# The denominator by one VectorE operation, the routing's small arithmetic on VectorE in another order, and the first loads split

## What was changed

In the third stage the denominator, without its 1, becomes one VectorE operation; ScalarE's logarithm adds the 1 as its bias, and the first Newton step adds it in its constant. GpSimd's two operations go. In the routing the products of the tile one-hots with the token numbers, and GpSimd's splits of the first expert's weights, are done by VectorE; the tables of units and loads are computed before the first split. GpSimd asks for the second gather before its products with the gate. The mask is loaded in three parts, the constants last. The diff, without the declarations of semaphores:

```diff
@@ -467,15 +467,18 @@
         traffic(0, 0)
         sp.dma_start(mask[:, 0:1, :], masks[:, 0:1, :]).then_inc(mask_in[0], 16)
         traffic(0, 1)
-        sp.dma_start(mask[:, 1:BPS, :], masks[:, 1:BPS, :]).then_inc(mask_in[1], 16)
-        sp.dma_start(cst[:, :], consts).then_inc(consts_in, 16)
+        sp.dma_start(mask[:, 1:3, :], masks[:, 1:3, :]).then_inc(mask_in[1], 16)
+        traffic(0, 2)
+        sp.dma_start(mask[:, 3:BPS, :], masks[:, 3:BPS, :]).then_inc(mask_in[2], 16)
+        traffic(0, 3)
         sp.dma_start(wg[:, :, :], w_gate.rearrange("(c p) e -> p c e", p=P)).then_inc(wg_in, 16)
         sp.dma_start(mid[:, :, :], modality_id.rearrange("(i p) w -> p i w", p=QB)).then_inc(small_in, 16)
         sp.dma_start(mbias[:, :, :], modality_bias.rearrange("(o m) e -> o m e", o=1).to_broadcast([QB, 2, E])).then_inc(small_in, 16)
         sp.dma_start(coef[:, 0:4], a.rearrange("(o m) -> o m", o=1).to_broadcast([P, 4])).then_inc(small_in, 16)
         sp.dma_start(coef[:, 4:6], b.rearrange("(o m) -> o m", o=1).to_broadcast([P, 2])).then_inc(small_in, 16)
-        for j in range(2, BPS):
+        for j in range(4, BPS):
             traffic(0, j)
+        sp.dma_start(cst[:, :], consts).then_inc(consts_in, 16)
         with sp.Fori(1, BATCH) as bi:
             for j in range(BPS):
                 traffic(bi, j)
@@ -614,17 +617,6 @@
 
         nc.gpsimd.memset(xg[:, :], 0.0).then_inc(xg_zero, 1)
 
-        def split_first(kind_hi, kind_lo, which, c):
-            pool.wait_ge(w_rounded[which], c + 1)
-            cut = (c * WSPLIT, (c + 1) * WSPLIT)
-            nc.gpsimd.tensor_tensor(ring(ring_of, 0, kind_lo, *cut), ring(raw_of, 0, kind_lo, *cut),
-                                    ring(ring_of, 0, kind_hi, *cut).bitcast(F32), ALU.subtract).then_inc(w_split[which], 1)
-
-        split_first(W1_HI, W1_LO, 0, 0)
-        pool.wait_ge(tile_hot_done, 1)
-        for v in range(2):
-            nc.gpsimd.tensor_tensor(tile_tok[:, :, v, :], tile_hot[:, :, :], in_tiles(tok_parts[:, v, :]), ALU.mult).then_inc(tile_tok_done, 1)
-
 
         for s in range(2):
             pool.wait_ge(x_stored[s], 16 * NB // 2)
@@ -657,14 +649,12 @@
             scatter(u - 3)
 
         gather(0)
-
+        pool.wait_ge(xT_done, 1)
+        gather(1)
+        pool.wait_ge(tile_hot_done, 1)
         for v in range(3):
             last = nc.gpsimd.tensor_tensor(tile_gate[:, :, v, :], tile_hot[:, :, :], in_tiles(gate_parts[:, v, :]), ALU.mult)
         last.then_inc(gate_hot_done, 1)
-        pool.wait_ge(xT_done, 1)
-        gather(1)
-        for c in range(DC * F // WSPLIT):
-            split_first(W2_HI, W2_LO, 1, c)
         pool.wait_ge(xT_done, 2)
         gather(2)
         tiles = filled_tiles(pool)
@@ -685,30 +675,12 @@
             pool.wait_ge(win_tail_split, 1)
             nc.gpsimd.tensor_tensor(win_tail_lo[:, :, :], win_tail_raw[:, :, :], win_tail_hi[:, :, :].bitcast(F32), ALU.subtract).then_inc(win_tail_split, 1)
 
-        ahead = 4
         split_wout(0)
         scatter(last_tile(pool))
-        for f in range(1, ahead):
+        for f in range(1, FD):
             split_wout(f)
-
-
-        def denominator(n, s):
-            pool.wait_ge(sq_out, n + 1)
-            settle(pool)
-            nc.gpsimd.tensor_scalar(den[:, s, :], den[:, s, :], coef[:, 7:8], 1.0, ALU.mult, ALU.add).then_inc(sq1_done, 1)
-            pool.wait_ge(sq1_done, n + 1)
-            pool.wait_ge(lin_out, n + 1)
-            nc.gpsimd.tensor_tensor(den[:, s, :], den[:, s, :], lin[:, s, :], ALU.add).then_inc(den_done, 1)
-
-        for f in range(FD):
-            denominator(f, f % SLOTS)
-            if f + ahead < FD:
-                split_wout(f + ahead)
-            if f == FD // 2:
+            if f == FD // 2 + 1:
                 split_win_tail()
-        with pool.Fori(FD // SLOTS, NG * FD // SLOTS) as r:
-            for s in range(SLOTS):
-                denominator(r * SLOTS + s, s)
 
 
     @block.scalar
@@ -849,14 +821,14 @@
             act.wait_ge(up_done, n + 1)
             if not isinstance(n, int) or n >= SLOTS:
                 act.wait_ge(lo_out, n - SLOTS + 1)
-            nc.scalar.activation(den[:, s, :], bank, ACT.Square).then_inc(sq_out, 1)
+            nc.scalar.activation(den[:, s, :], bank, ACT.Square)
             nc.scalar.activation(num[:, s, :], bank, ACT.Identity, bias=coef[:, 2:3], scale=coef[:, 3:4])
             nc.scalar.activation(lin[:, s, :], bank, ACT.Abs, scale=coef[:, 4:5]).then_inc(lin_out, 1)
 
         def reciprocal_guess(n, f):
             s = f % SLOTS
             act.wait_ge(den_done, n + 1)
-            nc.scalar.activation(lin[:, s, :], den[:, s, :], ACT.Ln).then_inc(ln_done, 1)
+            nc.scalar.activation(lin[:, s, :], den[:, s, :], ACT.Ln, bias=1.0).then_inc(ln_done, 1)
             act.wait_ge(ln_done, n + 1)
             nc.scalar.activation(lin[:, s, :], lin[:, s, :], ACT.Exp, scale=-1.0).then_inc(rec_out, 1)
 
@@ -925,8 +897,8 @@
             dve.wait_ge(s_done, 2 * n + half + 1)
             if from_block(n, 1):
                 dve.wait_ge(exp_done, 2 * n + half - 1)
-            if not from_block(n, 2):
-                dve.wait_ge(mask_in[n], 16)
+            if not from_block(n, 4) and n != 2:
+                dve.wait_ge(mask_in[min(n, 2)], 16)
 
             V.tensor_tensor(masked[:, half, :, :], ps[0:QB, PS0 + half, :].rearrange("p (h k) -> p h k", h=HH),
                             mask[:, bass.ds(n & (BPS - 1), 1), :].to_broadcast([QB, HH, KEYS]), ALU.add).then_inc(mask_added, 1)
@@ -1050,6 +1022,9 @@
         shape = [QB, NB, TCOLS]
         V.tensor_tensor(tile_hot[:, :, :], const("iota_tile", QB).rearrange("p (o t) -> p o t", o=1).to_broadcast(shape),
                         by_token(pos_f[:, 0, :], shape), ALU.is_equal).then_inc(tile_hot_done, 1)
+        dve.wait_ge(tile_hot_done, 1)
+        for v in range(2):
+            V.tensor_tensor(tile_tok[:, :, v, :], tile_hot[:, :, :], by_token(tok_parts[:, v, :], shape), ALU.mult).then_inc(tile_tok_done, 1)
         quarter = NB // 4
         slots = [QB, quarter, P]
         for n in range(4):
@@ -1110,10 +1085,6 @@
             V.tensor_scalar(y_sb[:, :], ps[:, CY, :], gate_tab[:, bass.ds(u, 1)], None, ALU.mult).then_inc(y_out, 1)
 
         dve.wait_ge(tables_done, 1)
-        dve.wait_ge(w_split[0], 1)
-        split_weights(0, 0, 0, 1)
-        xT_lo_evac(0)
-
         shape = [1, TCOLS, E]
         link(V.tensor_tensor(cmp_u[:, :, :], row(tend[0:1, :], shape, False), row(const("iota_tile", 1), shape, True), ALU.is_le))
         link(V.tensor_reduce(e_of[:, :], cmp_u[:, :, :], AX.X, ALU.add))
@@ -1130,11 +1101,8 @@
         link(V.tensor_tensor(cmp_f[:, :, :], row(k_of[:, :], shape, False), row(e_load[:, :], shape, True), ALU.is_lt))
         link(V.tensor_reduce(free_at[:, :], cmp_f[:, :, :], AX.X, ALU.add))
         V.tensor_copy(load_tab[:, 1, :], free_at[:, :]).then_inc(load_tab_done, 1)
-        dve.wait_ge(load_tab_done, 1)
-        n_used = used_experts(dve)
-        with dve.If(n_used > 1):
-            split_weights(1, 1, 0)
-        xT_lo_evac(1)
+        split_weights(0, 0, 0)
+        xT_lo_evac(0)
 
         shape = [1, E, TCOLS]
         link(V.tensor_tensor(cmp_f[:, :, :], row(k_of[:, :], shape, False), row(const("iota_e", 1), shape, True), ALU.is_lt))
@@ -1150,6 +1118,12 @@
         link(V.tensor_tensor(cmp_u[:, :, :], cmp_u[:, :, :], row(split_load[:, :], shape, False), ALU.mult))
         link(V.tensor_reduce(split_f[:, :], cmp_u[:, :, :], AX.X, ALU.add))
         V.tensor_copy(split_tab[:, :], split_f[:, :]).then_inc(split_tab_done, 1)
+        dve.wait_ge(load_tab_done, 1)
+        n_used = used_experts(dve)
+        with dve.If(n_used > 1):
+            split_weights(1, 1, 0)
+        xT_lo_evac(1)
+        split_weights(0, 0, 1)
         dve.wait_ge(gate_sorted, 1)
         gates = ps[:, 6, 0:3 * TCOLS].rearrange("p (v t) -> p v t", v=3)
         link(V.tensor_copy(gate_sum[:, :], gates[:, 0, :]))
@@ -1166,7 +1140,6 @@
             with dve.If(n > 0):
                 split_weights(n, half, 0)
             if isinstance(u, int):
-                dve.wait_ge(w_split[1], DC * F // WSPLIT)
                 with dve.If(n_used > 1):
                     split_weights(1, 1, 1)
             hT_lo_evac(u, range(1))
@@ -1191,9 +1164,13 @@
             V.tensor_tensor(x2T_lo[:, s, :, tok], ps[:, x2T_bank(n, t), :].rearrange("p (c t) -> p c t", c=DC),
                             x2T_hi[:, s, :, tok].bitcast(F32), ALU.subtract).then_inc(x2T_lo_out, 1)
 
+        def denominator(n, f):
+            s = f % SLOTS
+            dve.wait_ge(lin_out, n + 1)
+            V.scalar_tensor_tensor(den[:, s, :], den[:, s, :], coef[:, 7:8], lin[:, s, :], ALU.mult, ALU.add).then_inc(den_done, 1)
+
         def numerator1(n, f):
             s = f % SLOTS
-            dve.wait_ge(lin_out, n + 1)
             V.tensor_tensor(num[:, s, :], num[:, s, :], ps[:, h_bank(n, f), :], ALU.mult).then_inc(num_step, 1)
 
```

(12 more changed lines are left out.)

## The program it belongs to

```python
# attention, for chunks of 32 queries: 8 memory keys and up to 56 neighbours
scores = scale * q_c @ k_full.T
a = softmax(scores)                      # denominator + 1e-9
x = concat_heads(a @ v_full)             # 3072 x 512
# experts
logits = x @ w_gate + modality_bias[modality_id]
e_idx = argmax(logits, axis=1)
for e in range(8):
    m = e_idx == e
    out[m] = gate_w[m, None] * (relu(x[m] @ w1[e]) @ w2[e])   # 512 -> 1024 -> 512
# rational layer
h = out @ w_in                           # 512 -> 2048
P = a[0] + a[1]*h + a[2]*h**2 + a[3]*h**3
Q = 1.0 + abs(b[0])*abs(h) + abs(b[1])*h**2
return (P / (Q + 1e-6)) @ w_out          # 2048 -> 512
```

## Baseline

| | |
|---|---|
| Time, median of 3 runs | 1159.77 us (1158.28 to 1161.39) |
| The profiled execution's own time | 1157.95 us |
| Its span | 1156.1 us |
| TensorE (PE) busy | 1085.6 us, 94% |
| VectorE (DVE) busy | 832.8 us, 72% |
| ScalarE (ACT) busy | 616.4 us, 53% |
| GpSimd (POOL) busy | 385.1 us, 33% |
| Chain that ended last | PE 46%, DVE 34%, issue 15% |

### Profiler output for the unedited kernel

The page is one execution under the profiler, slowest core; times in us unless marked ns, Lnnn a source line. Parts: engine busy times, 40 slices in busy tenths (PEclk is TensorE's granted clock), DMA queues, the critical chain, the costliest instruction groups (busy, mean ns, idle before and its releaser), DMA issues.

```text
span 1156.1 us, 21546 instructions
## 1 busy us (share of the span) xinstructions
PE 1085.6 (94%) x6070; PEld 883.8 (76%) x6072; DVE 832.8 (72%) x1112; ACT 616.4 (53%) x1402; POOL 385.1 (33%) x393
## 2 busy tenths in 40 slices
PE   6999999259999999999988999999999999999997
PEld 4888887138888888888766777887787788788786
DVE  3888886964524122122239999999999999999997
ACT  3888886223433222222235666666666666666664
POOL 2343000461213121121258953333333333333332
PEclk9999999569999999999998999999999999999999
DMA  8888763327151111110241001001000100100100
GB/s 171 193 206 192 169 163 94 146 82 250 41 189 36 45 45 36 45 40 34 101 147 28 10 1 54 18 0 51 22 0 35 38 0 0 54 0 0 37 1 37
DMA packets 121709, 81.25 MB, mean 70 GB/s; under 512 B 99470, under 2 KB 100206, under 8 KB 121680
## 3 DMA queue, kind: packets, MB, share of 16 engines
q1 hardware_dynamic: 116416, 64.64, 20.0%
q0 software_dynamic: 5264, 16.26, 4.5%
HBM read 62.78 MB, written 19.40 MB: 71 GB/s over the span
## 4 chain that ended last, share of the span: by engine, by line
PE 46%; DVE 34%; issue 15%; DMA 2%; SPq 1%; ACT 1%; DVEq 0%; ACTq 0%; POOL 0%; POOLq 0%
DVE den L1213 8%; DVE gT_lo L1219 8%; DVE den L1211 5%; DVE num L1197 5%; PE ps L1465 4%; PE ps L1467 4%; PE ps L1466 4%; PE ps L1444 4%; PE ps L1446 4%; PE ps L1445 4%; PE ps L1331 3%; PE ps L1311 3%; PE ps L1321 2%; PE ps L1454 2%; PE ps L1351 2%
## 5 line engine op out<-in xcount | busy, mean ns | idle before, releaser
L698 POOL TENSOR_SCALAR den<-den,coef 128x512 f32<-128x512 f32 x96 | 80.8, 842 | 271.8 <-ACT den L852 271.8
L1552 PE MATMUL ps<-wout_hi,gT_hi 128*128 128x512 f32 x384 | 153.4, 399 | 11.8 <-DVE gT_lo L1219 8.4
L1554 PE MATMUL ps<-wout_hi,gT_lo 128*128 128x512 f32 x384 | 151.3, 394 | 0.0
L1553 PE MATMUL ps<-wout_lo,gT_hi 128*128 128x512 f32 x384 | 150.5, 392 | 0.0
L701 POOL TENSOR_TENSOR den<-den,lin 128x512 f32<-128x512 f32 x96 | 129.3, 1347 | 36.3 <-ACT lin L854 34.7
L1215 DVE SCALAR_TENSOR_TENSOR num<-num,coef,den 128x512 f32<-128x512 f32 x96 | 137.7, 1434 | 3.4
L1538 PE MATMUL ps<-x2T_hi,win_hi 128*128 (+1 forms) x336 | 133.0, 396 | 0.8 <-DVE num L1203 0.8
L1540 PE MATMUL ps<-x2T_hi,win_lo 128*128 (+1 forms) x336 | 133.0, 396 | 0.0
L1539 PE MATMUL ps<-x2T_lo,win_hi 128*128 (+1 forms) x336 | 132.8, 395 | 0.0
L852 ACT ACTIVATE den<-ps 128x512 f32<-128x512 f32 x96 | 57.6, 600 | 123.8 <-PE ps L1540 122.7
L1097 DVE TENSOR_TENSOR xT_lo<-ps,xT_hi 128x512 fp32r<-128x512 f32 x27 | 18.7, 691 | 121.4 <-ACT xT_hi L790 121.4
(11 more groups left out here) (199 smaller groups left out, 2485.4 us busy)
## 6 DMA issues: line engine op xcount, KB each, us to landing
w_raw<-moe_w SPq DMA_DIRECT2D x32, 512.0 KB, 6.0
k_in<-k SPq DMA_DIRECT2D x32, 240.0 KB
v_in<-v SPq DMA_DIRECT2D x32, 240.0 KB
q_in<-q SPq DMA_DIRECT2D x32, 192.0 KB
x_rows<-x_sb SPq DMA_DIRECT2D x32, 192.0 KB, 3.3
out<-out_sb SPq DMA_DIRECT2D x24, 256.0 KB, 2.1
x_raw<-y_rows SPq DMA_DIRECT2D x22, 256.0 KB, 2.6
wout_raw<-moe_w_out SPq DMA_DIRECT2D x4, 1024.0 KB, 7.7
```

What stands on the lines that cost most here:

```text
L1552: mm(bank, gT_hi[:, gs, tok], wout_hi[:, f, :], start=f == 0, stop=False, skip_group_check=True)
L1553: mm(bank, gT_hi[:, gs, tok], wout_lo[:, f, :], start=False, stop=False, skip_group_check=True)
L1554: last = mm(bank, gT_lo[:, gs, tok], wout_hi[:, f, :], start=False, stop=f == FD - 1, skip_group_check=True)
```

## Forecast, written ahead of the run

The prediction took TensorE's matmuls to bound nearly all of the kernel. Its terms, 3 + 3 + 2 in the third stage, 11 in the routing and 2 in attention, sum to 21 us less: 1159.8 - 21 = 1139 us, range 1130 to 1151.

## Measured

Change in run time: -2.2%.

The changed kernel takes 1134.2 us (median; 1133.64 to 1134.75), the kernel before 1159.79 us measured beside it. The ratio is 0.9782, 95% interval 0.9765 to 0.9799, that is some 25 us less. The profiled execution has a span of 1131.6 us against 1156.1 us.

A forecast was written before the change was run, and what follows sets the result against it.

The forecast's parts named there:

- The rational layer: Third stage: one more VectorE operation per block, about 0.69 us, replaces two GpSimd operations; 3, 3 and 2 us less.
- The rival: Rational layer, in the follow-up experiments: the gain came from a shorter chain of dependences through GpSimd; no chance stated.
- the steady part: Third stage, 700 to 1100 us: TensorE stays the limit and some of its idle time comes back, 3 us.
- the start: Beginning of the third stage, where TensorE waited 5.9 us for the remainder: 3 us less.
- the end: Final chain of the third stage: a shorter denominator lies directly on the path, 2 us less.
- the cap: Third stage: with TensorE the limit, at most the 3.6 us of idle time per 400 can come back.
- The routing: Between attention and expert products: serial, so stalls count in full; its terms together give 11 us less.
- The 4.24 us sum: Routing, the small tend sum on VectorE: without the first GpSimd split it shrinks by 4 us.
- the one-hot tables: Routing: token-number products cost VectorE a little but free the one-hot comparisons of contention, net 1 us.
- this last term: Routing: tables before the first tile's matmuls close the 8.10 us gap, minus some 2 us for splits: 6 us.
- Attention: First loads: third block's keys, a 4.88 us TensorE wait, asked for before the constants; 2 us of it counted.
- The other side: Third stage: VectorE falls behind TensorE by 0.3 us in each of 96 blocks, costing 29 us, about 1170 us; slower 0.04.

## Looking back

### Why the prediction was right, and which of its steps were wrong

**The total.** The forecast was 1139 us, 21 us less, in a range of 1130 to 1151; measured were 1134.2 us against 1159.8, a ratio of 0.978. The gain comes from three parts, none of which dominates: with the loads alone the kernel took 1155.1 us (ratio 0.9953), with the denominator alone 1151.6 us (0.9923), with the routing alone 1151.7 us (0.9925), and the product of the three is 0.980. The main cause, common to the two larger parts, is that VectorE and GpSimd hold each other: the operation that comes second makes no headway until the first has ended. A sum of 96x8 numbers took 4.24 us and ended 0.02 us after GpSimd's split of weights; without that split it took 0.16 us. The change takes GpSimd's elementwise work away from where VectorE was on the path. VectorE does 101 instructions more and is busy 59 us less.

The start of the rational layer in the kernel before shows the pattern best. There `den<-den,lin` and `num<-num,coef,den` are VectorE's operations of the quotient, with all their large inputs in SBUF. From its timeline:

```profile
606.94 1.66 DVE L1215 SCALAR_TENSOR_TENSOR num<-num,coef,den 128x512 f32<-128x512 f32 x1
608.02 1.06 POOL L678 TENSOR_SCALAR wout_hi<-wout_raw 128x512 fp32r<-128x512 f32 x1
...
608.52 1.09 DVE L1211 SCALAR_TENSOR_TENSOR den<-den,lin 128x512 f32<-128x512 f32 x1
...
609.16 1.58 POOL L680 TENSOR_TENSOR wout_lo<-wout_raw,wout_hi 128x512 fp32r<-128x512 f32 x1
609.65 1.64 DVE L1213 SCALAR_TENSOR_TENSOR den<-den,lin 128x512 f32<-128x512 f32 x1
```

VectorE's first one here ends at 608.60 us, just over half a microsecond after GpSimd's before it (from 606.45, 1.60 us long), the next at 609.61, again 0.53 us after GpSimd's at 609.08: they take turns, and what takes 0.69 to 0.75 us alone takes 1.1 to 1.7. GpSimd's operations grow too: its `wout_hi` takes 0.62 us at 603.27 us and 1.06 us here. The numerator, which reads one input from PSUM, isn't touched: 0.75 us with or without a neighbour. The Trainium skill says much the same on its page "SBUF — State Buffer", section "SBUF: two separate sides": the port pair that the two engines share is an exclusive lock that is held for the whole instruction, and VectorE wants it in a two-port mode, or with two SBUF inputs against a GpSimd operation that reads SBUF. By that rule the quotient's operations, with two SBUF inputs, should wait and the numerators, with one, should not, and the rows here agree (1.1 to 1.7 us against 0.75).

**The rational layer: 8 us forecast, 7.4 us between the two traces, 8.9 us by time with the denominator alone.** The mechanism was right: one VectorE operation of 0.76 us replaces two of GpSimd, and from 700 to 1100 us the last step of the quotient (the numerator times the reciprocal) went from 1491 to 752 ns and the remainder (the lo part of the result) from 991 to 684. That GpSimd's mere presence does this was shown by giving it four idle operations per block, which nobody waits for: the kernel took 1233 us. With two such operations per block, started when VectorE was at the denominator and at PSUM, it took 1134.9 us, no more than without them; so it is where GpSimd's work falls that counts, not how much there is, until it no longer fits. The rival, that the gain came from a shorter chain of dependences without GpSimd in it, has the trace against it: in the layer of the kernel before no other engine's idle time ended with a GpSimd denominator. But the parts of the sum were wrong, and that 8 us came so near to 7.4 is luck. Forecast were 3 us for the steady part, 3 for the start and 2 for the end; the traces give 7.8, -1.3 and 0.9:

- The steady part was capped at the 3.6 us per 400 us that TensorE was idle, and put at 3 us. It gave more, also because the layer lasts 559 us and not 400: the groups' stores came 91.35 us apart before and 90.12 us after, 1.23 us per group of 512 tokens, 1.35% or 5.4 us in 400, and the first group after its wait gave 2.8 us by itself (95.53 to 92.73 us). The step that failed is the cap, which took the idle time drawn in the profile for all of TensorE's pauses. The profile draws a matmul as 0.39 us although the next one starts after 0.23 us, and four transposes as 0.60 us although the next matmul starts after 0.36. The distances between the starts show what is missing. In one group of the kernel before (stores at 801.08 and 892.44 us) they are those of the changed kernel except at the change of groups: 0.80 us too long before the first matmul into a bank that VectorE has to copy out first, of which 0.56 us are drawn as idle (the lines below are from the change of groups just before), and 0.42 us in all around the two transposes that follow, most of it not drawn. Together these are 1.22 us, all of the gain per group. So TensorE lost its time once per group, where it needed something out of VectorE's overfull queue, and hardly between.

```profile
799.73 0.60 PE L1520 MATMUL ps<-ident,x_raw 128*128 128x128 f32 x4
...
800.15 1.28 DVE L1225 COPY out_sb<-ps 128x512 f32<-128x512 f32 x2
...
800.89 0.50 PE L1552 MATMUL ps<-wout_hi,gT_hi 128*128 128x512 f32 x1 [0.56 <-DVE out_sb L1225]
```

- The start was to give 3 us, since TensorE waited 5.9 us in all for the remainder. It gave nothing, and cost 1.3 us: TensorE's wait there is 5.86 us after and was 5.51 before, and the stretch from the layer's first product to the end of that wait grew from 21.3 to 22.5 us. GpSimd no longer makes denominators there, but its splits of the output weights follow each other without a pause and take turns with VectorE's denominator and quotient in the same way.
- The end was to give 2 us through a shorter denominator in the last chain. It gave 1 us at most: TensorE waited 2.5 us for the remainder in the last 56 us before and 1.5 us in the last 42 us after, and from its last pause to its last matmul it is 8.1 us in both. The last blocks wait for VectorE's queue of quotients, not for the denominator.

**The routing: 11 us forecast, 13.7 us between the two traces, 8.7 us by time with the routing alone.** The 4.24 us sum went to 0.16 us and the one-hot tables gave 1 us, as forecast. The 8.10 us gap before the second tile closed too, and this last term, forecast as 6 us, gave 8.6 between the token list and the second tile's first product. The two sizes of the whole differ, and in part because some of the 13.7 us hang on a fraction of a microsecond: in the trace with the routing alone GpSimd's copy of the second tile's indices came just behind VectorE's splits instead of just ahead of them, and TensorE waited 4.91 us before the second tile's first product instead of 1.96. My reading that the stall behind GpSimd's split (9.21 us for a clamp of 32 numbers) was the whole of that gap was too narrow. With the splits on VectorE but in the old order the kernel took 1142.4 us, a ratio of 0.985, and so gave back nearly all that the routing brings. There GpSimd's next piece of work, its products with the gate, stood in the same place and held the clamp for 5.71 us; and VectorE's 4.48 us of splits, put right behind the token list, held GpSimd's issue of the first gather for 4.90 us instead of 1.13 (in the kernel before, beside one split of 2.27 us, it took 2.69). The first tile's transposes came 7.2 us later after the list; the 3.4 us of this that the issue doesn't make up lie between its end and the transposes. By that end 2 MB of weights had been asked for, and that the gather stood behind them is my reading. With the splits made to wait for the gather the issue was back at 1.13 us and the kernel at 1139.3 us. So the order matters as much as the choice of engine: the tables fit between the token list and the gather's landing, where GpSimd only issues a DMA. The price is new: TensorE waits 4.53 us for VectorE before the first expert product, and the first 13 matmuls after it take 5.5 us instead of 3.0, at a granted clock of 0.50, the lower of its two levels.

The Trainium skill's page "SBUF — State Buffer", section "Who interferes with whom", reports that an operation with two tensor inputs did not hold up GpSimd's making of descriptors, and infers that it takes only the read side. Here a subtraction with two SBUF inputs did hold the issue of a gather, 4.90 us against 1.13, and the measurement decides. Whether it was the reading of the indices that waited or the writing of the descriptors, no run here separates.

**Attention: 2 us forecast, 4.0 us between the traces, 5.5 us by time with the loads alone.** The mechanism, keys asked for before the constants, was right, and the term too small. I had taken back half of TensorE's 4.88 us wait for later blocks that would stand behind the small loads; their loads came in time: after 10 us TensorE waited for keys or values 0.6 us at a time at most. The clock added to it: from 10 to 30 us the mean granted clock was 0.91 before, with the wait in it, and 1.00 after. How much of the 4 us that is, no run separates.

**The other side.** The case for a slower kernel, VectorE falling behind TensorE with its added operation, didn't occur: VectorE was busy 352 of 400 us in the steady part. The run with four idle GpSimd operations shows what it would have looked like: groups 109 us apart.

### What to carry to other kernels

Before counting a VectorE operation as work, compare its duration with the shortest of the same shape: what exceeds it and ends with a GpSimd operation, or about half a microsecond after one, belongs to GpSimd, and moving GpSimd's work to VectorE can make VectorE less busy. Look in both directions, since a long VectorE operation also holds the issue of a gather, and place short table work in the time in which GpSimd only issues DMA. Where matmuls are drawn longer than the distance of their starts, the idle time that the profile shows for TensorE is a lower bound of what can come back; compare the distances of the starts instead, and they also say at which place of the loop the time is lost.

### What the runs showed of the hardware that was not expected

- GpSimd's issue of an indirect DMA took 1.13 us alone, 2.69 us beside one VectorE split of 2.27 us and 4.90 us beside two; with the splits moved behind it, 1.13 us again.
- 150 us of GpSimd work in 400 us cost nothing (1134.9 us) where its two operations per block fell beside VectorE's denominator and its operations on PSUM, though each took 1.06 us there; twice the number of operations cost some 99 us.
- The loss is not in proportion to GpSimd's work. That a VectorE that is late meets GpSimd more often and so stays late is how I read it; no run isolates it. In the kernel before VectorE was busy 392.6 of 400 us in this state, with about 4.5 us of work per block of 5.7 us if its operations had their undisturbed lengths (four of 0.68 to 0.69 us, two of 0.75 us, and 0.2 us for the copies out of PSUM that come now and then).
